# First batch of k, q and p turned on TensorE, and the phase-one output turned by VectorE

## The diff under test

For batch 0, k, q and p are loaded by whole rows (four tokens of 256 B side by side for k, q and v), turned on TensorE through the identity and copied out of PSUM by ScalarE and VectorE. The loads of v and of the first weights are issued by GpSimd once the first half of q is in. The weights' first splits come earlier in ScalarE's list, and idle turns are added on TensorE. For every x2 tile, VectorE turns 32x32 blocks in SBUF after the product, and four DMAs store the tile by features. In phase two x2 arrives by features, TensorE forms V times g alone, and VectorE adds the x2 tile as it empties the bank, in ScalarE's place.

```diff
-WEIGHTS_AFTER = {"scores2": 1, "sm1": 3}
-
-
-IDLE_TURNS = {(0, "scores2"): 88, (0, "outB"): 32}
+WEIGHTS_AFTER = {"pp": 4, "sm1": 2}
+IDLE_TURNS = {"first": 24, (0, "scores2"): 96, (0, "outB"): 48}
...
-    items = [("start_loads",)]
+    items = [("start_loads",), ("p0",), ("k0",)]
     nw = 0
-    for step in UNIT_STEPS:
+    for step in UNIT_STEPS[UNIT_STEPS.index("scores1"):]:
+        if step in ("qA", "qB"):
+            continue
         items.append(("attn", 0, step))
         if step == "scores1":
-            items += [("load_z", 1, 0), ("load_z", 1, 1)]
-        elif step not in ("kA", "kB", "qA", "qB"):
-            items += loads_after(0, step)
-        if step == "pv":
-            items.append(("omu",))
+            items += [("q0",), ("load_z", 1, 0), ("load_z", 1, 1), ("load_p", 1)]
+        elif step == "pv":
+            items += [("load_v", 1), ("omu",)]
+        elif step == "a":
+            items.append(("q0_tails",))
...
-    x2_dram = nc.dram_tensor("x2_scratch", (B * S, DM), F32, kind="Internal").ap()
+    x2_dram = nc.dram_tensor("x2_scratch", (DM, B * S), F32, kind="Internal").ap()
...
-        att.z_early = sb("kq_parts_early", [P, KQ - ZS, KB, NP], scope=early)
+        att.k0, att.q0 = [sb(f"{name}_rows", [P, CT, TT, 2, D], scope=early) for name in ("k", "q")]
+        att.p0 = sb("p_rows", [NP, H, D], scope=early)
...
-    x2 = sb("x2", [P, TPC, DM], scope=phase_a)
+    x2 = sb("x2", [P, TPC + 1, DM], scope=phase_a)
...
-    x2_t = [sb("x2_tiles", [P, CB // P, DM])]
+    x2_t = [sb("x2_tiles", [P, CT, CB])]
...
+    def pe_first_rows(pe, rows, done, c):
+        for t in range(TT - 1):
+            last = nc.tensor.matmul(first_bank(c)[:, t * P:(t + 1) * P], rows[:, c, t, :, :], ident[:, :],
+                                    start=True, stop=True, is_transpose=True)
+        last.then_inc(done, 1)
+    def pe_first_tails(rows, done, to):
+        for c in range(CT):
+            last = nc.tensor.matmul(to[:, c * D:(c + 1) * D], rows[0:TAIL, c, TT - 1, :, :], ident[0:TAIL, 0:TAIL],
+                                    start=True, stop=True, is_transpose=True)
+        last.then_inc(done, 1)
+    def pe_first(pe, which):
+        L = att
+        if which == "p0":
+            pe.wait_ge(L.p0_in, 16)
+            for c in range(CT):
+                last = nc.tensor.matmul(bank[2][:, c * NP:(c + 1) * NP], L.p0[:, 2 * c:2 * c + 2, :],
+                                        ident[0:NP, 0:NP], start=True, stop=True, is_transpose=True)
+            last.then_inc(L.p0_ps, 1)
+        elif which == "k0":
+            for c in (0, 2, 1, 3):
+                pe.wait_ge(L.k0_in[c], 16 * 2)
+                pe_first_rows(pe, L.k0, L.k0_ps, c)
+            pe.wait_ge(L.k0_tail_in, 16 * 2)
+            pe_first_tails(L.k0, L.k0_ps, bank[0])
+        elif which == "q0":
+            for c in range(CT):
+                if c % 2 == 0:
+                    pe.wait_ge(L.q0_in[c // 2], 16 * 4)
+                pe_first_rows(pe, L.q0, L.q0_ps, c)
+        else:
+            pe.wait_ge(L.q0_ok, 1)
+            pe.wait_ge(L.q0_tail_in, 16 * 2)
+            pe_first_tails(L.q0, L.q0_ps, first_bank(0))
...
+    def act_first(act, which):
+        L = att
+        if which == "p0":
+            act.wait_ge(L.p0_ps, 1)
+            nc.scalar.activation(L.pT[:, :, :].rearrange("p c n -> p (c n)"), bank[2][:, 0:CT * NP], ACT.Copy,
+                                 scale=SCALE).then_inc(L.p0_ok, 1)
+        elif which == "k0":
+            for i, c in enumerate((0, 1)):
+                act.wait_ge(L.k0_ps, 2 * i + 1)
+                nc.scalar.activation(L.kqT[:, c, 0:full], first_bank(c), ACT.Copy).then_inc(L.k0_act, 1)
+            act.wait_ge(L.k0_ps, CT + 1)
+            nc.scalar.activation(L.kqT[:, :, full:S], first_tails(bank[0]), ACT.Copy).then_inc(L.k0_act, 1)
+    def dve_first(dve, which):
+        L = att
+        if which == "k0":
+            for i, c in enumerate((2, 3)):
+                dve.wait_ge(L.k0_ps, 2 * i + 2)
+                nc.vector.tensor_copy(L.kqT[:, c, 0:full], first_bank(c)).then_inc(L.k0_dve, 1)
+        elif which == "q0":
+            dve.wait_ge(L.s1_ps, 1)
+            for c in range(CT):
+                dve.wait_ge(L.q0_ps, c + 1)
+                nc.vector.tensor_copy(L.kqT[:, c, 0:full].rearrange("p (r t) -> p t r", t=TT - 1),
+                                      first_bank(c).rearrange("p (t r) -> p t r", t=TT - 1)).then_inc(L.q0_ok, 1)
+            dve.wait_ge(L.q0_ps, CT + 1)
+            nc.vector.tensor_copy(L.kqT[:, :, full:S], first_tails(first_bank(0))).then_inc(L.q0_ok, 1)
...
+        return 0 if t == 1 else TPC
...
+            dve.wait_ge(x2_ok, TPC + TPC * C + at + 1)
+            if at == 1:
+                dve.wait_ge(x2s_lo, TPC * C + 1)
+                ge(dve, x2_out[1], 64 * C)
+            else:
+                ge(dve, x2_out[0], 64 * (2 * C + at // 2))
+            nc.vector.transpose(blocks(x2[:, x2_place(at), :]), blocks(x2[:, at, :])).then_inc(x2_turned, 1)
...
-            pe.wait_ge(x2_in[half], 16 * (p + 1))
             pe.wait_ge(g_in, 32 * (batches_of(p, half)[-1] + 1))
-        tiles = x2_t[1 if (p, half) == (0, 1) else 0]
-        for t in range(w // P):
-            nc.tensor.matmul(u_bank[n % 2][:, t * P:(t + 1) * P], tiles[:, t, ct * P:(ct + 1) * P], ident[:, :],
-                             start=(t == 0), stop=False, is_transpose=True)
         for b in batches_of(p, half):
             a, z = max(lo, S * b) - lo, min(lo + w, S * (b + 1)) - lo
             col = PAD + lo + a - S * b
             last = nc.tensor.matmul(u_bank[n % 2][:, a:z], g4[b % 2][:, ct * P:(ct + 1) * P],
-                                    v4[:, col:col + z - a], start=False, stop=(b == batches_of(p, half)[-1]))
+                                    v4[:, col:col + z - a], start=True, stop=True)
         last.then_inc(u_ps, 1)
 
-    def act_u(act, p, n):
+    def dve_u(dve, p, n):
         half, ct = divmod(n, CT)
         w = PAIRS_B[p][1]
-        act.wait_ge(u_ps, 2 * CT * p + n + 1)
-        if p > 1:
-            act.wait_ge(out_done[1], 64 * (len(TILES) - 1) * (p - 1))
-        nc.scalar.activation(acc[p % 2][:, ct, half, 0:w], u_bank[n % 2][:, 0:w], ACT.Copy).then_inc(u_raw, 1)
+        dve.wait_ge(u_ps, 2 * CT * p + n + 1)
+        if ct == 0:
+            dve.wait_ge(x2_in[half], 16 * (p + 1))
+            if p > 1 and half == 0:
+                dve.wait_ge(out_done[1], 64 * (len(TILES) - 1) * (p - 1))
+        tiles = x2_t[1 if (p, half) == (0, 1) else 0]
+        nc.vector.tensor_tensor(acc[p % 2][:, ct, half, 0:w], u_bank[n % 2][:, 0:w], tiles[:, ct, 0:w],
+                                ALU.add).then_inc(u_raw, 1)
...
+    def load_first_rows(eng, src, to, h, done):
+        eng.dma_start(to[:, h // 2, 0:TT - 1, h % 2, :],
+                      src[0, h, 0:full, :].rearrange("(r t) d -> r t d", t=TT - 1)).then_inc(done, 16)
+    def load_first_tail(eng, src, to, done):
+        for hp in range(2):
+            eng.dma_start(to[0:TAIL, :, TT - 1, hp, :],
+                          src[0, hp:H:2, full:S, :].rearrange("c s d -> s c d")).then_inc(done, 16)
+    def load_first_v(eng):
+        for half in range(2):
+            heads = slice(4 * half, 4 * half + 4)
+            eng.dma_start(att.vn[:, heads, 0:TT - 1, :].rearrange("p h t d -> p h (t d)"),
+                          v[0, heads, 0:full, :].rearrange("h (r t) d -> r h (t d)", t=TT - 1)).then_inc(att.v0_in, 16)
+        eng.dma_start(att.vn[0:TAIL, :, TT - 1, :], v[0, :, full:S, :].rearrange("h s d -> s h d")).then_inc(att.v0_in, 16)
...
-                for i in range(CT // 2):
-                    load_z(sp, 0, i)
-                for i in range(CT, KQ):
-                    load_z(sp, 0, i)
+                for h in range(H // 2):
+                    load_first_rows(sp, k, att.k0, h, att.k0_in[h // 2])
+                load_first_tail(sp, k, att.k0, att.k0_tail_in)
+                for h in range(H):
+                    load_first_rows(sp, q, att.q0, h, att.q0_in[h // 4])
+                load_first_tail(sp, q, att.q0, att.q0_tail_in)
...
-            rows = x2_dram[lo:lo + w, :].rearrange("(t p) d -> p t d", p=P)
-            sp.dma_start(x2_t[1 if (p, half) == (0, 1) else 0][:, 0:w // P, :], rows).then_inc(x2_in[half], 16)
+            chunks = NCH if p > 0 else 3
+            sp.wait_ge(x2_out[0], 64 * 2 * chunks)
+            sp.wait_ge(x2_out[1], 64 * chunks)
+            sp.dma_start(x2_t[1 if (p, half) == (0, 1) else 0][:, :, 0:w],
+                         x2_dram[:, lo:lo + w].rearrange("(c p) n -> p c n", p=P)).then_inc(x2_in[half], 16)
...
-                sp.wait_ge(x2_ok, TPC + TPC * C + t + 1)
-                rows = x2_dram.rearrange("(n p) d -> n p d", p=P)
-                sp.dma_start(rows[TPC * C + t, :, :], x2[:, t, :]).then_inc(x2_out[t], 16)
+                sp.wait_ge(x2_turned, TPC * C + t + 1)
+                lo = (TPC * C + t) * P
```

(111 more changed lines are left out.)

30 lines of the change are left out of this document (12 added, 18 removed).

## The program it belongs to

```python
def sm_attn(qq, kk, vv):
    s = scale * np.matmul(qq, kk.transpose(0, 1, 3, 2))
    a = np.exp(s - np.max(s, axis=-1, keepdims=True))
    return np.matmul(a / (np.sum(a, axis=-1, keepdims=True) + 1e-09), vv)
p_packed = sm_attn(p, k, v)
x = sm_attn(q, p_packed, p_packed)                # (8, 8, 576, 64) -> (8, 576, 512)

x_prev = x shifted by one token
k = np.maximum((mu_k * x + (1 - mu_k) * x_prev) @ w_k, 0.0)          # 512 -> 1024
r = sigmoid((mu_r * x + (1 - mu_r) * x_prev) @ w_r)
x2 = r * (k * k @ w_v)

h = x2.transpose(0, 2, 1) @ U @ V                 # over the 576 tokens, rank 32
u = x2 + h.transpose(0, 2, 1)
out = u + np.maximum(u @ w_ch1, 0.0) @ w_ch2      # 512 -> 2048 -> 512
```

## Where the time went without the edit

| what | before |
|---|---|
| median of three runs | 1389.3 us |
| profiled execution, time and span | 1390.35 us, 1388.1 us |
| TensorE matmul busy | 1321.4 us (95%), 7714 instructions |
| VectorE busy | 911.0 us (66%) |
| ScalarE busy | 718.7 us (52%) |
| GpSimd busy | 213.8 us (15%) |
| chain that ended last, TensorE's share | 81% |
| DMA packets, all and under 512 B | 378353 and 249416 |
| store of one x2 tile, issue to landing (median of 36) | 2.1 us |

### Profiler output for the unedited kernel

One profiled execution on the slowest core, in us unless ns is written; L12 is line 12 of the kernel. 1 busy time (PEld: TensorE's weight loads), 2 busy tenths in 40 slices (PEclk: granted clock), 3 DMA queues, 4 the chain that ended last, 5 costly groups with the idle time before them and its releaser, 6 DMA issues.

```text
span 1388.1 us, 21456 instructions
## 1 busy us (share of the span) xinstructions
PE 1321.4 (95%) x7714; PEld 1134.6 (82%) x7714; DVE 911.0 (66%) x1490; ACT 718.7 (52%) x1268; POOL 213.8 (15%) x297
## 2 busy tenths in 40 slices
PE   2699999999999999999999999999999999999996
PEld 1677888878888888998999999888887888788885
DVE  2678778677777776754547673847468563866556
ACT  1465664555555556644546554645465544655352
POOL 4560122221122103701002001200021000200000
PEclk9799999999999999999999999999999999999998
DMA  9644464636354414964887898787756886578765
GB/s 169 159 99 79 115 146 138 158 113 133 119 138 133 97 50 121 309 204 138 270 253 241 264 280 282 218 242 210 216 183 192 253 223 199 175 209 210 218 192 126
DMA packets 378353, 252.52 MB, mean 182 GB/s; under 512 B 249416, under 2 KB 292776, under 8 KB 378248
## 3 DMA queue, kind: packets, MB, share of 16 engines
q1 hardware_dynamic: 368224, 239.18, 62.0%
q0 software_dynamic: 4480, 10.98, 2.8%
q10 hardware_dynamic: 5544, 0.98, 0.5%
HBM read 201.25 MB, written 49.81 MB: 181 GB/s over the span
## 4 chain that ended last, share of the span: by engine, by line
PE 81%; DVE 8%; SPq 5%; DMA 2%; issue 2%; ACT 2%; ACTq 0%; DVEq 0%
PE bank L1050 25%; PE bank L1136 24%; PE bank L805 11%; PE bank L791 10%; PE bank L770 7%; SPq L1310 4%; DVE mixed L743 1%; PE bank L946 1%; SPq L1325 1%; DMA w_parts<-early_out 1%; PE bank L874 1%; PE bank L587 1%; DMA kq_parts_early<-in_q 1%; PE bank L951 1%; PE bank L574 1%
## 5 line engine op out<-in xcount | busy, mean ns | idle before, releaser
L1136 PE MATMUL bank<-hid_parts,w_ring 128*128 128x512 f32 (+1 forms) x1680 | 355.4, 369 | 5.0 <-issue 2.3
L1050 PE MATMUL bank<-u_parts,w_ring 128*128 128x512 f32 (+1 forms) x1680 | 354.3, 368 | 2.1 <-ACT hid L1072 1.3
L1136 PEld LDWEIGHTS bank<-hid_parts,w_ring 128*128 128x128 f32 x1680 | 303.2, 188 | 55.7 <-issue 16.4
L1050 PEld LDWEIGHTS bank<-u_parts,w_ring 128*128 128x128 f32 x1680 | 305.2, 188 | 42.0 <-issue 2.9
L1159 ACT ACTIVATE hid_parts<-hid_raw 128x512 fp32r<-128x512 f32 (+1 forms) x280 | 165.0, 590 | 143.1 <-PE bank L1136 141.9
L1165 DVE TENSOR_TENSOR hid_parts<-hid_raw,hid_parts 128x512 fp32r<-128x512 f32 (+1 forms) x280 | 187.1, 674 | 67.8 <-ACT hid_parts L1159 64.5
L791 PE MATMUL bank<-xk_hi,wk_hi 128*128 128x384 f32 x384 | 132.8, 346 | 4.5 <-DVE xk_lo L762 4.5
L791 PE MATMUL bank<-xk_lo,wk_hi 128*128 128x384 f32 x384 | 129.8, 338 | 0.0
L791 PE MATMUL bank<-xk_hi,wk_lo 128*128 128x384 f32 x384 | 129.8, 338 | 0.0
L825 ACT ACTIVATE square<-bank 128x384 f32<-128x384 f32 x96 | 47.0, 490 | 144.4 <-PE bank L791 133.2
L1095 DVE TENSOR_TENSOR hid_raw<-bank,hid_z 128x512 f32<-128x512 f32 (+1 forms) x40 | 25.5, 638 | 139.0 <-PE bank L1050 136.6
(11 more groups left out here) (158 smaller groups left out, 1910.2 us busy)
## 6 DMA issues: line engine op xcount, KB each, us to landing
w_ring<-w_parts SPq DMA_DIRECT2D x560, 256.0 KB, 3.5
w_parts<-early_out SPq DMA_DIRECT2D x21, 896.0 KB, 5.2
w_parts<-piece_out SPq DMA_DIRECT2D x11, 896.0 KB, 5.1
x_scratch<-x SPq DMA_DIRECT2D x36, 256.0 KB, 2.1
kq_parts<-in_k SPq DMA_DIRECT2D x120, 72.0 KB, 2.5
kq_parts<-in_q SPq DMA_DIRECT2D x112, 72.0 KB, 2.4
v_rows<-in_v SPq DMA_DIRECT2D x56, 128.0 KB
x_tiles<-x_scratch SPq DMA_DIRECT2D x6, 1024.0 KB, 7.1
```

The lines of the kernel that those rows point to most:

```text
L1050: last = nc.tensor.matmul(to, wring[:, e % RW, ct, a, :], uc[:, pos, b, ct, 0:w], start=(pos in FRESH and ct == 0 and a == 0 and b == 0), ...
L1136: last = nc.tensor.matmul(role(st, j, BANK_OF[pos])[:, 0:w], wring[:, e % RW, j, a, :], hid[:, no % RH, b, 0:w], start=(pos in FRESH and i ...
```

## Measured

Change in run time: -0.41%.

The change took 0.4% off, less than a third of what was forecast: 1383.2 us median of 20 runs (1379.05 to 1387.18) against 1390.57 us for the kernel before in 20 runs (1382.61 to 1395.63), a ratio of 0.9959, 95% interval 0.9945 to 0.9973. The forecast was 1364 us, in a range of 1352 to 1376.

What follows compares the result with a forecast made beforehand. TensorE was taken to bound the kernel except in the head. From 1389.3 us, minus 13 (head), minus 15.8 (phase two), plus 3 gave 1363.5, predicted as 1364 us, range 1352 to 1376.

Steps and rivals of the forecast that it cites:

- 28.8 forecast: Head and phase two together: minus 13 us in the head and minus 15.8 us in phase two.
- Phase one, forecast at 3 us: Phase one: plus 2 us for later evacuations and splits, plus 1 us for the last store's landing.
- the turns on VectorE at 2 us: Phase one: 36 turns of about 0.7 us, 25 us in all, fit VectorE; evacuations and splits sometimes later, plus 2 us.
- the last store at 1 us: Last x2 store must land before phase two writes over its buffers: plus 1 us.
- loads come later but were issued far ahead: Stores of 2048 pieces of 128 B per tile, 74 thousand packets more, on DMA engines 51% busy.
- The strongest way to the other side: Small stores fill DMA queues, VectorE waits, TensorE stops 1 us at each of 36 tiles, head gains nothing: about 1409 us.
- The head, forecast at 13 us: Start of kernel, batch 0: whole-row loads bring the second scores earlier; weight splits may cost 1 us; minus 13 us.
- the first scores at 11 us and the second scores at 25: Head: k in and turned at about 11 us instead of 15.4, second scores near 25 us instead of 39.
- the 24 us from there to the first chunk stay: Head: the time from the second scores to the first chunk's matmuls stays 24 us.
- Phase two, forecast at 15.8 us: Phase two: 144 turns of x2 tiles (36 tiles by 4 blocks) leave TensorE, minus 15.8 us; V times g stays.
- The price of 0.11 us for a turn: Phase two: turns priced from the chain, where three took 0.33 us amid matmuls that never waited.

## Afterwards

### Why the prediction was wrong

**The main cause.** Head and phase two gained 25.4 us, of 28.8 forecast, and phase one gave 17.8 of it back. The x2 stores, in four DMAs of 512 pieces of 128 B each for a tile, hold up SyncE, which issues nearly every transfer in program order. Behind them the stores of the weight pieces and the load of V leave late, ScalarE stands for them with a bank unemptied, and TensorE waits. Stored as one DMA of whole rows, with the turns kept (and x2's values not reaching the output), the kernel took 1371.1 us (ratio 0.9873, interval 0.9846 to 0.9901) against 1383.2 us with the change (0.9959, 0.9945 to 0.9973), and phase one lost 6.5 us instead of 17.8. Either form of the cost is enough: one DMA with 2048 small pieces left 1381.0 us, and four DMAs of whole rows made the kernel before slower, 1399.0 against 1391.1 us (ratio 1.0062, interval 1.0035 to 1.0088).

**Phase one, forecast at 3 us, measured at 17.8: the step that failed.** With the 2.6 us of turns that left phase one as well, the new cost there was 20.4 us. The prediction priced the turns on VectorE at 2 us and the last store at 1 us, and of the 74 thousand small pieces it said only that "loads come later but were issued far ahead". It weighed the pieces against the mean busy share of the DMA engines, 51%, and never counted issues: 108 more at about half a microsecond on SyncE. That share rose only to 56%. The price of the turns was about right: without them phase one was 1.7 us shorter and the kernel took 1379.2 us (ratio 0.9915, 0.9884 to 0.9946). The strongest way to the other side named stores that hold up VectorE at each tile and weights and v that come late; it was SyncE that they held up, and it showed at a handful of places, not at each tile. There were three waits of 3.6, 3.7 and 4.5 us, against none over 1.3 before.

**The clock was not in the sum.** TensorE's waits grew by 13.0 of the 20.4 us. Behind the wait of 3.6 us and during the other two the granted clock fell from 1.00 to 0.50, for 3.4, 6.8 and 6.8 us, where the kernel before held 1.00 from 93 to 1380 us; matmuls of 512 columns started 0.43 us apart there in place of 0.22. Half of the 14.8 us for which TensorE was busy in these stretches is 7.4 us, an estimate, which is what the waits leave. No run took the clock away by itself, but the same sum of waits and clock comes within 0.8 us of phase one's loss in the traces of all six experiments too. The clock also holds most of what the single store of whole rows still lost: waits 3.6 us and clock 5.0.

**The head, forecast at 13 us, measured at 10.1.** The prediction had the first scores at 11 us and the second scores at 25: they came at 10.6 and 25.95 us. Its sentence that the 24 us from there to the first chunk stay was wrong: they became 30.6. VectorE stood until 31.19 us for small constants whose loads were queued behind the weights, and two of its operations were stretched, to 2.3 and 2.5 us, beside GpSimd's splits, which now run at the same time. From the first chunk to the end of the head it then took 46.5 us in place of 50.1, at the granted clock 1.00 throughout where the kernel before had 9.6 us at 0.50, and this gave part of it back. With the constants loaded first the first chunk started at 48.5 us instead of 56.6 and the kernel took 1379.6 us (ratio 0.9923, 0.9901 to 0.9945), an interval that overlaps the change's own; one trace of it lost 21.4 us in phase one.

**Gains ahead of phase one are not all kept.** The prediction added head and rest. With the head's part alone, on the old stores, the head ended 8.7 us earlier and phase one took 3.9 us more, nearly all in the last chunk, where V is awaited; the kernel took 1383.2 us (0.9953, 0.9934 to 0.9973). That is the time of the whole change: turn, stores and phase two together were worth nothing that can be measured.

**Phase two, forecast at 15.8 us, measured at 15.4: close, and in part by luck.** The price of 0.11 us for a turn, taken from the chain and not from the 0.27 us of one row, held, and VectorE's sum in ScalarE's place brought no wait. But only 120 of the 144 turns stood in phase two, 13.2 us. Another 1.3 us is a wait of the kernel before that the prediction did not name and that is gone; some 0.9 us stays unexplained. The wait, in the list of the kernel before:

```profile
PE bank L1050 <- ACT hid L1072: 1.3, 1, 1.3
```

**What stays open.** The profiles are one for each kernel, and the heads of kernels with the same head ended up to 5 us apart, so the parts are good to a few microseconds. Whether the 2048 pieces wait in the making of the descriptors or in the DMA engines was not told apart, nor was a kernel made that keeps the small pieces but issues them from another engine.

### What to carry to other kernels

Cost a store by the time it takes of the engine that issues it, the issues and the small pieces that the next issues wait for, and look at what stands behind it in that engine's order; the busy share of the DMA engines does not show it. When a change frees the bottleneck in two stages, check the stage between them, which keeps its own deadlines. Where TensorE begins to wait some microseconds at a time, add what the granted clock takes behind the wait.

### What the runs showed of the hardware

- One DMA of 2048 pieces of 128 B took SyncE 0.51 us to issue where one of 512 pieces took 0.50 (1.98 us for four), but the eight loads behind it took 7.64 us in place of 5.97; over seven such places 6.3 us on average, against 5.2 us behind one DMA of 128 rows of 2 KB.
- Splitting one store of 128 rows of 2 KB into four of 32 rows, same bytes and pieces, turned 0.6 us of SyncE's time for a tile into 2.0, on average from 110 to 600 us, and cost the kernel 8 us.
- A VectorE operation over 18 columns took 2.54 us beside four instructions of GpSimd's split of the weights and ended with the last of them; the same operation took 0.17 us at 43.83 us of the same trace, beside another split.
- With waits of TensorE of 3.6, 3.7 and 4.5 us the granted clock fell to 0.50 for 3.4 to 6.8 us. It also fell behind waits of 2.2 and 2.4 us (the head alone; one whole-row store), and not behind one of 2.1 us in the kernel after nor one of 2.9 us in the kernel before with four stores.
